# Other places for the gated sums and output weights, stores of sums ahead of loads, and the last chunks two a step

## What was changed

In the plain phase `gh` and `gl` lie behind the sums instead of before the weights; eleven weight slabs instead of twelve are loaded during retention. In the fast phase each `wo_lo` lies behind its own `wo_hi`. The waits that guard the overlaid buffers follow the new places. The queue issues a sum's store ahead of the next load of sums and the next slabs, and the units that round sums are others. The chunks of the last group of the first layer are one a place, two a step over four steps, where they were two a place over two steps.

```diff
+X_START = 4 * HALF + 4 * GROUP * DM
-W1A = 12
+W1A = 11
...
-            gh = sb("gh", [P, RING, TC], F32R, first)
-            gl = sb("gl", [P, RING, TC], F32R, first)
...
             s_op = blocks("s_op", 2, 4 * AW, first)
+            gh = sb("gh", [P, RING, TC], F32R, first)
+            gl = sb("gl", [P, RING, TC], F32R, first)
...
-            wo_hi = [sb(f"wo_hi{i}", [P, GROUP, DM], F32R, second) for i in range(2)]
-            with ExitStack() as s:
-                wo_raw = [sb(f"wo_raw{i}", [P, GROUP, DM], F32, s) for i in range(2)]
-            wo_lo = [sb(f"wo_lo{i}", [P, GROUP, DM], F32R, second) for i in range(2)]
+            wo_hi, wo_raw, wo_lo = [], [], []
+            for i in range(2):
+                wo_hi.append(sb(f"wo_hi{i}", [P, GROUP, DM], F32R, second))
+                with ExitStack() as s:
+                    wo_raw.append(sb(f"wo_raw{i}", [P, GROUP, DM], F32, s))
+                wo_lo.append(sb(f"wo_lo{i}", [P, GROUP, DM], F32R, second))
...
+            ab_raw = sb("ab_raw", [P, 4 * AW], F32, second)
             a0 = [sb(f"a0_{i}", [P, HALF], F32, second) for i in range(2)]
-            ab_raw = sb("ab_raw", [P, 4 * AW], F32, second)
...
         def chunks(v, place):
             q, late = (v - 3) // 2, (v - 3) % 2
-            if v < 3 or q >= V1 // 2:
+            if v > V1:
+                n = 8 * (V1 // 2 - 1) + 2 * (v - V1 - 1) + place
+                return [n] if n < SHARES1 else []
+            if v < 3:
                 return []
             return [8 * q + 4 * late + 2 * place + i for i in range(2)]
+
+        def sums_over(end):
+            return NF1 * (NT - 1) + (end - 8 * TC - 4 * TC - 1) // (2 * W1) + 1
...
-        prep_steps = {(0, 9): 0, (0, 12): 1, (1, 1): 2, (1, 2): 3, (1, 4): 4, (1, 5): 5, (1, 7): 6,
+        prep_steps = {(0, 6): 0, (0, 9): 1, (0, 12): 2, (1, 0): 3, (1, 2): 4, (1, 4): 5, (1, 6): 6,
                       (1, 8): 7}
...
             def load_ops(v):
                 if v < WBUF:
-                    end = XBUF * 2 * SUPER + 2 * WOP * (v + 1)
-                    sp.wait_ge(y_done, NF1 * (NT - 1) + (end - 1) // (2 * W1) + 2)
+                    sp.wait_ge(y_done, sums_over(X_START + XBUF * 2 * SUPER + 2 * WOP * (v + 1)))
...
             def load_out1(q):
+                if q == 0:
+                    sp.wait_ge(h_ready, NF1 * NT)
+                    sp.wait_ge(gl_ready, NF1 * NT)
                 if q < 2:
-                    sp.wait_ge(h_ready, NF1 * NT)
-                    sp.wait_ge(y_done, NF1 * NT)
+                    sp.wait_ge(y_done, sums_over(4 * HALF + 2 * GROUP * DM * (q + 1)))
...
             for p in range(NF1 // 2):
+                store_s(p)
                 if p + 2 < NF1 // 2:
                     load_s(p + 2)
                     store_slabs(p + 2)
-                store_s(p)
...
# ScalarE, round_op(j, i) of the first tile
-                    act.wait_ge(y_done, NF1 * (NT - 1) + (2 * SUPER * (i + 1) - 1) // (2 * W1) + 2)
+                    act.wait_ge(y_done, sums_over(X_START + 2 * SUPER * (i + 1)))
...
             def gate_high(p, i):
                 half, row = [(0, 0), (1, 0), (1, 1), (0, 1)][i]
+                if p == 0:
+                    act.wait_ge(y_done, NF1 * NT - 1 + row)
```

## The computation

```python
# retention over 4 batches, 8 heads, 576 positions, head size 64
ret = (q @ k.T) / sqrt(D) * where(i >= j, gamma**(i - j), 0)
x = (ret @ v)  # reordered to 2304 tokens x 512
# first layer: d_ff = 2048
h = x @ w_in
g = where(h >= 1, h, where(h <= -1, 0, (h + 1)**2 / 4))
x = g @ w_out
# second layer: d_ff = 1536
a = x @ w_a
b = x @ w_b
out = (a * b) @ w_out2
```

## Where the time went without the edit

| what | value |
|---|---|
| time, median of 3 | 890.16 us (890.07 to 892.68) |
| profiled execution: time, span | 892.33 us, 890.5 us |
| TensorE busy | 867.1 us, 97% |
| VectorE, ScalarE, GpSimd busy | 58%, 39%, 20% |
| granted TensorE clock, mean | 0.992 |
| DMA share at 150 to 160, 160 to 170, 170 to 175 us | 1.03, 1.03, 1.06 |
| DMA share at 210 to 215, 215 to 220 us | 0.01, 0.02 |
| DMA share at 225 to 230, 230 to 235 us | 1.00, 1.05 |
| loads of `wop` from the fourth on: first issued | 222.22 us |
| TensorE busy, of 50 us each, at 450, 500 and 550 us | 48.55, 48.98, 49.87 us |

### Its profile

The page is one execution under the profiler, slowest core; times in us unless marked ns, Lnnn a source line. Parts: engine busy times, 40 slices in busy tenths (PEclk is TensorE's granted clock), DMA queues, the critical chain, the costliest instruction groups (busy, mean ns, idle before and its releaser), DMA issues. The chain is left out here.

```text
span 890.5 us, 14103 instructions
## 1 busy us (share of the span) xinstructions
PE 867.1 (97%) x5520; PEld 828.8 (93%) x5520; DVE 514.3 (58%) x873; ACT 348.4 (39%) x650; POOL 182.5 (20%) x198
## 2 busy tenths in 40 slices
PE   7999999989799999999999999999999999999998
PEld 6989999979799999999999899999999999999996
DVE  4776777566534666345776666774434574434343
ACT  1235565445444444453543444342223242223220
POOL 4652123311322323222453333100000000000000
PEclk9999999989899999999999999999999999999999
DMA  9999466953736444653545575465454855454622
GB/s 350 326 362 350 177 223 220 396 222 114 337 100 244 177 170 174 229 184 131 202 157 210 191 281 209 185 231 209 159 213 166 271 179 213 166 213 166 215 69 71
DMA packets 47665, 188.35 MB, mean 212 GB/s; under 512 B 3568, under 2 KB 16368, under 8 KB 38896
## 3 DMA queue, kind: packets, MB, share of 16 engines
q1 hardware_dynamic: 47456, 187.26, 57.3%
q10 hardware_dynamic: 144, 0.20, 0.1%
HBM read 137.63 MB, written 49.81 MB: 210 GB/s over the span
## 5 line engine op out<-in xcount | busy, mean ns | idle before, releaser
L682 PE MATMUL score_b<-xop_hi,wop 128*128 128x384 f32 x416 | 141.0, 339 | 7.6 <-DMA wop<-w_ops 4.8
L686 PE MATMUL score_b<-xop_hi,wop 128*128 128x384 f32 x416 | 139.9, 336 | 0.0
L684 PE MATMUL score_b<-xop_lo,wop 128*128 128x384 f32 x416 | 139.6, 336 | 0.0
L682 PE MATMUL score_a<-xop_hi,wop 128*128 128x384 f32 x312 | 105.5, 338 | 0.0
L684 PE MATMUL score_a<-xop_lo,wop 128*128 128x384 f32 x312 | 104.8, 336 | 0.0
L686 PE MATMUL score_a<-xop_hi,wop 128*128 128x384 f32 x312 | 104.8, 336 | 0.0
L682 PEld LDWEIGHTS score_b<-xop_hi,wop 128*128 128x128 f32 x416 | 78.3, 188 | 12.5 <-DVE a L947 5.1
L684 PEld LDWEIGHTS score_b<-xop_lo,wop 128*128 128x128 f32 x416 | 78.4, 188 | 1.2
L686 PEld LDWEIGHTS score_b<-xop_hi,wop 128*128 128x128 f32 x416 | 78.4, 188 | 0.0
L1191 ACT ACTIVATE p<-score_b 128x384 f32<-128x384 f32 x52 | 25.5, 490 | 100.6 <-PE score_b L686 100.6
L944 DVE SCALAR_TENSOR_TENSOR prod<-prod 128x384 f32<-128x384 f32 x64 | 37.3, 583 | 40.1 <-ACT prod L1175 40.1
(11 more groups left out here) (166 smaller groups left out, 2102.4 us busy)
## 6 DMA issues: line engine op xcount, KB each, us to landing
wop<-w_ops SPq DMA_DIRECT2D x40, 1792.0 KB, 7.4
w_ops<-wop SPq DMA_DIRECT2D x12, 1792.0 KB, 6.5
kq<-k_q SPq DMA_DIRECT2D x16, 576.0 KB, 7.3
wo_raw<-w_out SPq DMA_DIRECT2D x9, 1024.0 KB, 9.4
kvt<-kv_tok SPq DMA_DIRECT2D x16, 512.0 KB, 6.4
w_ops<-s_op SPq DMA_DIRECT2D x8, 1024.0 KB, 5.7
wo_hi<-w_outs SPq DMA_DIRECT2D x8, 1024.0 KB, 7.3
wo_lo<-w_outs SPq DMA_DIRECT2D x8, 1024.0 KB, 9.4
```

Source lines behind the costliest of these rows:

```text
L682: pe.matmul(o, w[:, 0, at], xop_hi[b][:, k, :], start=(start and k == 0), stop=False, skip_group_check=True)
L684: pe.matmul(o, w[:, 0, at], xop_lo[b][:, k, :], start=False, stop=False, skip_group_check=True)
L686: mm = pe.matmul(o, w[:, 1, at], xop_hi[b][:, k, :], start=False, stop=(k == 1), skip_group_check=True)
```

## Forecast, written ahead of the run

The prediction took TensorE to bound the kernel, busy back to back but for two holes, each followed by about half clock. It summed 890.2 - 7 - 6.5 - 1 to about 876 us, likeliest 876.5, range 872.5 to 883.

## On the chip

Faster: a run takes 1.4% less time than it did.

The kernel after took 877.68 us (median of 4, 877.23 to 878.23) where the kernel before took 890.12 us (median of 4, 889.49 to 892.68) on the same chip. The ratio is 0.9855, 95% interval 0.9835 to 0.9875; (1 - 0.9855) x 890.1 is 12.9 us less. The profiled execution has a span of 876.4 us and a mean granted clock of 1.000 (before 890.5 us and 0.992). TensorE's matmuls are the same 5520.

The account below looks back on a forecast made before the run.

Parts of the forecast that it names:

- The time and the way: Whole kernel: likeliest 876.5 us and faster, with chance 0.91 for faster, 0.05 for within 0.3% and 0.04 for slower.
- the sum of 14.5 us: Whole kernel: 7 us for the second plain tile, 6.5 for the start of the fast steps, 1 for the layer boundary.
- The first two terms: Holes in the second plain tile and at the start of the fast steps: both close, gaining 7 and 6.5 us.
- the first hole: Second plain tile: TensorE waits 4.2 us for a gated low half; slow clock costs 1.8 us, recovery behind 0.6 us.
- The hole at the start of the fast steps: 4.8 us operand wait closes: output weights load early on idle DMA engines, operands land some 3 us early; 6.5 us.
- The hole in the second plain tile, the failed step: Closes: stores first and spread rounding give a buffer about 16.8 us where an estimated 12 us is needed; 7 us.
- The boundary of the layers, the undersized term: Layer boundary: two last chunks a step fill the steps where most of 1.7 us of waits for b lies; 1 us.
- The strongest other way: Units 16 to 24: fuller DMA queue delivers sums or slabs later, first hole grows several times; about 895 us, slower 0.04.

## Afterwards

### Why the prediction was right, and where it was not

**The main cause.** The kernel was bounded by TensorE, which had two holes with a stretch of about half clock behind each, and a thinly filled stretch at the boundary of the layers. The change closed all three without adding work to TensorE. The largest part is 4 MB of output weights that no longer stand in the queue right ahead of the fourth load of operands. With these loads alone put back the kernel took 882.64 us, 5.7 us more by the ratio to the kernel before on the same chip, and TensorE waited 5.0 us for that load. The second is that sums are rounded at other units of the plain tiles, seven of the eight of them earlier: with the old units alone put back 881.85 us, 4.0 us more. The third is that the last chunks of the first layer fill four steps and not two: with that alone put back 880.65 us, 3.6 us more. Together 13.3 us, against 12.9 us measured for the whole. Each of the three is uncertain by some 2 us as a ratio; by the stages of the traces they are 5.7, 5.2 and 3.6 us.

**The time and the way** were as forecast: 876.5 us said, 877.68 us measured, faster. But the sum of 14.5 us had two terms too large and one too small, and one reason given for a term was wrong: that the time came within 1.2 us is partly luck, as the errors went against each other. The first two terms don't follow from their own parts either: the first hole was priced at 4.2 + 1.8 + 0.6 = 6.6 us and put in with 7, the second at 4.8 + 1.3 + 1.2 = 7.3 us and put in with 6.5.

**The hole at the start of the fast steps.** Said: output weights loaded early, from around 210 us, use idle DMA engines and are over before the next operands are asked for, which land some 3 us early; 6.5 us. Right in mechanism. The loads were issued at 203.7 us, right behind one of operands, so the engines were not idle (share 0.97, 1.02 and 0.97 from 205 to 220 us), but the fourth operands landed at 224.8 us, 2.3 us before TensorE came to them. Measured: the stretch from the first fast product to the first chunk went from 35.3 to 29.7 us, 5.6 us, and back to 35.4 us with the loads late. The rest of what the hole cost was taken by a wait of 1.5 us for a product of VectorE that stood hidden behind the load. It is in all five traces without this hole and in neither of the two with it.

**The hole in the second plain tile, the failed step.** Said: the hole closes because the store of a sum is queued first and because the units are spread, which gives four units (16.8 us) for a round trip of some 12 us; 7 us. The hole did close, but the order of the queue had no part in it that the runs can tell: with the old order and the new units the kernel took 878.19 us, 1.0 us more by the ratio and within its interval, and the last sums were ready at 171.8 us, with stores first at 173.3 us. Old units with the new order brought the whole hole back (881.85 us, a wait of 4.3 us). And the round trip was not 12 us: ScalarE's late roundings of sums, each with a wait ahead of it, start 8.7 to 9.2 us apart in either order, and a buffer is used by every second sum, so it takes about 18 us. The forecast looked at one buffer's round trip as latency. By the figures of the traces the pace there is set by throughput: each sum brings a store of 1 MB, a load of 0.5 MB and slab stores of 1.75 MB, 3.4 million bytes in all. In the 8.7 to 9.2 us between two late roundings that is some 380 GB/s, and the DMA engines stand at a share of 1.01 to 1.06 from 150 to 175 us in the kernel before. Changing places in this full queue changed only which of its entries was waited for. The new units ask for the same bytes sooner: in the kernel before the DMA share is 0.02, 0.00 and 0.00 from 100 to 115 us, in the kernel after it is 0.40, 1.00 and 0.55 there. That the early start rather than the wider spacing does it is argued from these shares; no run moved one without the other. In the kernel after the last sum is ready 0.9 us before ScalarE rounds it. TensorE has more room than that: in the kernel before ScalarE waited 3.4 and 2.6 us for the two sums ahead of the last, and TensorE did not wait; it did after the 5.1 us that followed.

**What the new units cost.** Not foreseen: the first tile now has three roundings of sums, in its seventh, tenth and thirteenth unit, where it had two, in the tenth and thirteenth. Each takes ScalarE 1.04 us and VectorE 1.21 us, in units where both also split weights, and the gated halves fall behind: the low half of the thirteenth unit starts 58.5 us after the first plain product, 55.9 us in the kernel before and 56.0 us with the old units put back. Shortly after, both engines split the next tile's tokens. TensorE then waits twice from 130 to 135 us, 0.6 and 0.9 us, and that window is busy for 3.55 us; with the old units it is 5.00 us, and 4.69 us with the old order too. So where 7 us were forecast, only 4.2 were gained in the plain tiles.

**The boundary of the layers, the undersized term.** Said: 1 us, as most of 1.7 us of waits for b lies there. Measured: 3.2 us between the traces, 3.6 us by the run with the old chunks. Two things were off. Only 0.3 us of those 1.7 lie at the boundary (at 504.7 us); the longest, 1.2 us, lies at 452.4 us, 60 us ahead of the first rows, and was not touched at all. And the list of waits understates the loss there: in 15 us ahead of the first rows the kernel before had 75 matmuls where the kernel after has 91, about 3 us at 0.173 us each. The weight loads stood idle for 3.3 us, the matmul row showed 1.2 us idle, and the listed waits are 1.1 us. The Trainium skill, "Perfetto Trace Analysis", section "Identifying the Most-Contended Engine", says to judge TensorE's headroom by how busy its weight loads are (or by its MFU, the share of its peak arithmetic that is used), since matmuls are pipelined; this case agrees, 3.3 us against 1.2 us where 3.2 were won.

**The strongest other way**, a fuller queue that makes the sums later still, did not come: no wait of TensorE for a gated low half is over 0.6 us in the kernel after.

**Left open.** The stretch up to the first plain product is 1.1 us shorter in the trace after, and 66.3 to 67.4 us in six traces of kernels that are alike there, against 68.5 in the one of before. One weight slab less is loaded in it, but no run isolates that. About 1.0 us of the difference is a single wait at 60.1 us, in the trace of the kernel before alone, for which the profile shows no releaser. The other places in SBUF were not tried alone: by the program they are what lets the output weights load before the last plain product, and the gain of that is the 5.7 us above.

### What to carry to other kernels

Before reordering a queue, look at the DMA share around the wait: here, at 1.0, the order moved little, and units that ask for the same bytes in an earlier idle stretch moved much. When buffers of one phase lie over those of another, keep the ones read last in the old phase away from those that are loaded first and in bulk in the new, so that large loads are out of the queue before the urgent ones. For steps that lack filler, count matmuls or weight loads in windows and don't trust the list of waits, and when a hole closes, look for the shorter wait that stood behind it.

### What the runs showed of the hardware

A matmul of 384 columns is recorded with 334 ns but starts 173 ns after its neighbour, so a gap of up to 160 ns leaves no trace in the busy time of TensorE: at the boundary of the layers about 3 us were lost and 1.2 us were shown. A wait of 1.5 us left the granted clock at 1.00 each time it came, while waits of 3.8 to 5.0 us were followed by windows at 0.50 to 0.72. Ahead of the very first matmul every trace has a wait of about 5 us, and the profile gives the windows behind that one 1.00. With the DMA engines at a share of 1.01 to 1.06 one queue with loads and stores of 0.25 to 1 MB moved 352 to 405 GB/s.
